# Stacking transfers that write every third partition instead of a block of sixteen

## The diff under test

Each of the twelve transfers writes 16 partitions, one for each of 16 channels. Before, slab k goes to partitions 16k to 16k + 15 of the cosine or the sine half. After, it goes to partitions k, k + 3, k + 6, ..., k + 45 of that half. q and k are permuted in the same way, and their products sum over these partitions. D is 48, KP is 3; Q[h] and K[h] have 2 * D = 96 rows.

```diff
                 for j, name in enumerate(("QC", "QS")):
                     seen(u, name)
                     for k in range(KP):
-                        r = D * j + 16 * k
-                        sp.dma_start(Q[h][r:r + 16, :, 0:BLK + UC], T[j][:, k, 0:BLK + UC]).then_inc(s_lq, 16)
+                        sp.dma_start(Q[h][D * j + k:D * (j + 1):KP, :, 0:BLK + UC], T[j][:, k, 0:BLK + UC]).then_inc(s_lq, 16)
                 for j, name in enumerate(("KC", "KS")):
                     seen(u, name)
                     for k in range(KP):
-                        r = D * j + 16 * k
-                        sp.dma_start(K[h][r:r + 16, :, 0:BLK], T[2 + j][:, k, 0:BLK]).then_inc(s_lk, 16)
+                        sp.dma_start(K[h][D * j + k:D * (j + 1):KP, :, 0:BLK], T[2 + j][:, k, 0:BLK]).then_inc(s_lk, 16)
```

## What the kernel has to compute

```python
# attention: B, H, S, D = 4, 8, 768, 48
mag = np.sqrt(a_re * a_re + a_im * a_im)
scale = np.minimum(mag, 0.999) / (mag + 1e-06)
a_re_n, a_im_n = (a_re * scale, a_im * scale)
for t in range(S):
    new_re = ar * S_re - ai * S_im
    new_im = ar * S_im + ai * S_re
    S_re, S_im = (new_re + k_t v_t^T, new_im)
    y[:, :, t] = einsum('bhd,bhde->bhe', q[:, :, t], S_re)
# first layer: 3072 tokens, 384 -> 2048 -> 384
h = x @ w_in
g = (a0 + a1 h + a2 h^2 + a3 h^3) / (1 + |b0| |h| + |b1| h^2 + 1e-6)
x = g @ w_out
# experts: 8, 384 -> 1024 -> 384, the best one for each token
out[mask] = gate_w[mask, None] * (np.maximum(x[mask] @ w1[e], 0) @ w2[e])
```

## Where the time went without the edit

| | us |
|---|---|
| median of 3 runs | 1293.63 |
| lowest and highest | 1292.81, 1294.15 |
| the profiled execution | 1296.16 |
| its span in the trace | 1294.4 |
| TensorE matmul busy | 1120.2 (87%) |
| VectorE busy | 641.2 (50%) |
| ScalarE busy | 559.0 (43%) |
| GpSimd busy | 164.5 (13%) |
| DMA queue of SyncE, share of 16 engines | 24.0% |

### Profiler output for the unedited kernel

One profiled execution on the slowest core, in us unless ns is written; L12 is line 12 of the kernel. 1 busy time (PEld: TensorE's weight loads), 2 busy tenths in 40 slices (PEclk: granted clock), 3 DMA queues, 4 the chain that ended last, 5 costly groups with the idle time before them and its releaser, 6 DMA issues.

```text
span 1294.4 us, 15939 instructions
## 1 busy us (share of the span) xinstructions
PE 1120.2 (87%) x5483; PEld 816.7 (63%) x5484; DVE 641.2 (50%) x1084; ACT 559.0 (43%) x760; POOL 164.5 (13%) x113
## 2 busy tenths in 40 slices
PE   0069899799899799899899899988389899999996
PEld 0068766566567467567567567544367788888884
DVE  4626368679679579669689545454111111111110
ACT  5333367577477477477487354554000000011110
POOL 3112012012112012012112000000000000000000
PEclk9999989999899899899899899999599999999999
DMA  9541711711811801801800900300252711111113
GB/s 286 87 79 37 98 32 37 91 39 38 124 24 37 130 20 38 131 17 37 123 25 1 186 4 1 116 1 19 80 207 92 251 34 36 36 35 35 35 36 115
DMA packets 53605, 92.22 MB, mean 71 GB/s; under 512 B 4755, under 2 KB 47780, under 8 KB 53152
## 3 DMA queue, kind: packets, MB, share of 16 engines
q1 hardware_dynamic: 37920, 55.97, 24.0%
q10 hardware_dynamic: 12096, 25.96, 5.7%
q0 software_dynamic: 3520, 9.47, 2.2%
HBM read 61.39 MB, written 12.42 MB: 57 GB/s over the span
## 4 chain that ended last, share of the span: by engine, by line
PE 61%; DVE 18%; issue 8%; DMA 6%; ACT 5%; SPq 1%; ACTq 0%; DVEq 0%; POOL 0%; POOLq 0%
PE PB L1317 15%; PE PB L1441 12%; PE PB L1451 11%; PE PB L1330 9%; PE PB L1236 3%; PE PB L1257 3%; DVE mw L1044 2%; DMA ST<-w 2%; PE PB L1272 2%; DVE mt L1045 2%; DMA ST<-tmp 2%; PE PB L1268 2%; DVE ST L837 2%; ACT mt L571 2%; PE PB L1404 1%
## 5 line engine op out<-in xcount | busy, mean ns | idle before, releaser
L1317 PE MATMUL PB<-xT,win_sb 128*128 128x384 f32 x768 | 279.4, 516 | 13.7 <-DVE mt L1047 13.6
L1330 PE MATMUL PB<-wout_sb,g_sb 128*128 128x392 f32 x768 | 268.1, 499 | 3.8 <-DVE g_sb L1055 3.8
L1317 PEld LDWEIGHTS PB<-xT,win_sb 128*128 128x128 f32 x768 | 150.9, 204 | 113.1 <-issue 17.7
L1330 PEld LDWEIGHTS PB<-wout_sb,g_sb 128*128 128x128 f32 x768 | 143.6, 192 | 100.0 <-DVE g_sb L1055 5.1
L1441 PEld LDWEIGHTS PB<-im_sb,ST 128*128 128x128 f32 x1488 | 176.5, 197 | 16.9 <-DMA ST<-w 8.4
L1441 PE MATMUL PB<-im_sb,ST 128*128 128x128 f32 x1488 | 177.4, 281 | 7.5 <-DMA ST<-w 6.3
L1451 PE MATMUL PB<-ST,tmp 128*128 128x384 f32 x496 | 165.4, 487 | 5.2 <-ACT tmp L571 5.2
L1451 PEld LDWEIGHTS PB<-ST,tmp 128*128 128x128 f32 x496 | 91.8, 190 | 63.5 <-issue 6.0
L571 ACT ACTIVATE tmp<-PB 128x512 f32<-128x512 f32 x31 | 18.5, 597 | 256.1 <-PE PB L1441 212.6
L571 ACT ACTIVATE mw<-PB,coef 128x768 f32<-128x768 f32 x64 | 57.6, 899 | 149.3 <-PE PB L1317 149.1
L1044 DVE SCALAR_TENSOR_TENSOR mw<-mw,coef,PB 128x768 f32<-128x768 f32 x64 | 64.4, 1007 | 103.7 <-ACT mt L571 103.7
(11 more groups left out here) (154 smaller groups left out, 1335.9 us busy)
## 6 DMA issues: line engine op xcount, KB each, us to landing
ST<-w ACTq DMA_DIRECT2D x16, 1536.0 KB, 10.1
ST<-tmp SPq DMA_DIRECT2D x48, 193.5 KB, 6.4
ST<-tmp SPq DMA_DIRECT2D x48, 192.0 KB, 12.4
re_sb<-xs SPq DMA_DIRECT2D x32, 193.0 KB, 2.3
re_sb<-re_t SPq DMA_DIRECT2D x8, 576.0 KB, 5.1
im_sb<-im_t SPq DMA_DIRECT2D x8, 576.0 KB, 6.9
k_sb<-k_t SPq DMA_DIRECT2D x8, 576.0 KB, 5.6
q_sb<-q_t SPq DMA_DIRECT2D x8, 576.0 KB, 7.6
```

Source lines behind the costliest of these rows:

```text
L1317: ins = mm(PB[:, B_H[i % 2], 0:BLK], win_sb[:, k, i * 128:(i + 1) * 128], xT[:, h, k, :], start=(k == 0), stop=(k == KT - 1))
L1330: ins = mm(PB[:, B_X2[t], 0:DM + E], g_sb[:, i % NG, t * 128:(t + 1) * 128], wout_sb[:, i, :], start=(i == 0), stop=(i == NF - 1))
```

## Expected

The prediction took the stacking's destination partitions as the limit, with TensorE waiting at unit starts. Later waits 27.5, first unit 8 and clock net 4 sum to 39.5 us, taken as 38: 1256 us, range 1245 to 1274.

## Measured

Change in run time: -2.8%.

| | before | after |
|---|---|---|
| median, us | 1293.89 | 1257.58 |
| lowest to highest, us (4 runs each) | 1292.81 to 1295.09 | 1255.89 to 1259.65 |
| span of the profiled execution, us | 1294.4 | 1255.8 |
| TensorE matmul busy, us | 1120.2 | 1109.3 |
| DMA queue of SyncE, share of 16 engines | 24.0% | 20.5% |

The ratio is 0.972, with a 95% interval of 0.9703 to 0.9737. The same 53,605 packets with 92.22 MB are moved as before.

The account below looks back on a forecast made before the run.

Parts of the forecast that it names:

- The limit: Stacking transfers: the destination, sixteen neighbouring partitions, holds them at 118 GB/s, against 282 for opening loads on all 128 partitions.
- The gain in rate: Stacking transfers: spreading each write over 46 partitions makes them 1.5 to 1.7 times as fast.
- The later waits: TensorE's six later waits at unit starts for the last stacking transfer, 27.5 us together, all go.
- The first unit: TensorE's wait in the first unit: 8 of 16.8 us go; the rest is issue and latency.
- Clock and new waits: Per unit 0.4 to 2 us more from the clock, less new mid-unit waits from VectorE and ScalarE: about 4 us net.
- The forecast other side: Stacking: a cost per packet raised by scattered partitions; 100 GB/s, landings 3.5 us later, 1321 us; slower by over 0.2%: 0.05.
- the net remainder: The clock's gain less new waits in mid-unit, about 4 us net over the units.

## Afterwards

### Why the prediction was right

The main cause, as measured: the destination partitions set the rate of the stacking transfers, and TensorE stood waiting for the last of them at seven of eight unit starts. With rows in steps of three a unit's twelve transfers take 15.9 us and not 22.4, and TensorE's waits there fall from 44.3 to 10.2 us.

- The limit. The forecast took sixteen neighbouring partitions as what held the transfers at 118 GB/s, as the opening loads, on all 128 partitions, moved 282 with the DMA engines at a share of 0.97 against 1.11. That held. With the same packets and issues, only the destination rows moved, the kernel took 1281.7 us with the cosine half in steps of three, 1262.9 with the sine half, 1257.6 with both and 1252.2 with steps of two within blocks of 32 partitions. Count partitions in groups, four neighbours and the four that lie 32 further on. The order follows the most rows that fall on one such group (4 in a block, 3 in the cosine half, 2 in the sine half and with steps of two). It does not follow the spread, which was 46 partitions in both halves and 31 with steps of two. It does not follow the number of groups that a transfer reaches either: that is eight for the cosine half in steps of three and eight with steps of two, at 132 to 134 and 200 to 216 GB/s. The Trainium skill, page "SBUF — State Buffer", section "Door 1: The DMA port swizzle", gives the map of partitions to ports by which these groups were counted, four neighbours and the four 32 further on; the traces agree. It also says that partitions 0 to 31 and 0 to 63 reach the same eight ports; here sixteen rows spread over 31 and over 61 partitions took 13.95 and 13.75 us. Its figure of about 109 GB/s for partitions 0 to 15, with which the forecast said that the rows agree, lies 8% under the 118 measured.
- The gain in rate. The forecast was 1.5 to 1.7 times, from the wider spread. This term was too large: the stacking became 1.41 times as fast (22.4 / 15.9). What fell short is the cosine half, whose twelve groups of four fold onto eight, so that three of sixteen rows meet on the fullest. Changed alone it took only 1.3 us off the 22.4, and the sine half 5.0.
- The later waits. All six (27.5 us) were to go, since 1.4 times was enough. They went, with 0.4 us to spare at the third unit start, where the forecast rates would have left 1.4 to 3.1 by the same reckoning (22.4 less the wait of 6.1, less 22.4 / 1.5 or 22.4 / 1.7). The thin margin didn't cost anything. The forecast also spoke of a wait at each of the eight unit starts; there were seven, as at the second TensorE had 0.4 us of idle time, ended by ScalarE.
- The first unit. Of its wait of 16.8 us 8 were to go, and 6.5 did (to 10.2), short for the same reason; with steps of two, 8.5 went.
- Clock and new waits. The forecast was 0.4 to 2 us per unit from the clock, less new waits in mid-unit, 4 us net. The net size was met, 4.5 us: the span fell by 38.6 us and these waits by 34.1. But that is partly luck, as it didn't come up where it was forecast. Up to the last unit start the span shrank by 33.4 us, 0.7 less than the waits did. The last two stages behind that start, with no stacking in them, gave 5.2, of which 1.5 in the expert stage, which was to stay. An estimated 2.8 of the 5.2 is the slow stretch behind the last stall: the granted clock was 0.50 for four microseconds and 0.79 for the next four, and is 1.00 there now. Behind the six later stalls the granted clock was 0.50 to 0.59 for four microseconds, after 3.1 to 6.1 us of idle time, and is 1.00 without the stall. By these clocks that is worth an estimated 11.6 us, the top of the forecast's 2 us per unit. Yet TensorE's busy time fell by 10.9 us in all, and by only 4.5 ahead of the last unit start, as slow stretches stand elsewhere instead: in the second unit, for one, busy time rose from 86.4 to 89.1 us, with the clock at 0.50 shortly ahead of the third unit start. What places those isn't shown. Against the 10.9 stand 6.4 us of idle time that came up elsewhere, 5.0 of it one new wait for ScalarE.

The sum of 39.5 us, taken as 38, met 36.3 in the medians and 38.6 in the spans; the terms for the first unit and for the net remainder were off by 1.5 and 0.5 us in opposite directions. The forecast other side, a dearer packet on scattered partitions, didn't show: the DMA share stayed at 1.05 to 1.11 while the rate rose.

### What to carry to other kernels

When a transfer inside on-chip memory keeps the DMA engines busy at a low rate, compare its rate with that of a transfer over all 128 partitions, and count how many of its destination rows fall on the same group of partitions; if the rows may be permuted, as they may in a contraction, choose the step so that the fullest group gets the fewest, which need not be the widest step. Price it by the wait that it ends: here 1.41 times the rate was just enough for six of seven waits, and the further step to 2 of 16 rows everywhere brought 2 us of stacking per unit, of which only the first unit had a wait left to shorten, by 2.0 us. That kernel took 5.4 us less all the same, and most of the rest goes with the clock: TensorE's busy time for the same matmuls was 3.7 us less, at a mean granted clock of 0.971 and not 0.966. A stall can cost a slow clock behind it as well, but don't count all of that as a gain: slow stretches turned up elsewhere, and the mean granted clock rose only from 0.959 to 0.966.

### What was not expected of the hardware

A stall had covered another one. At the jump back of the loop over the units, ScalarE's queue stands still for 5.5 us with nothing that releases it (the chain of waits after; start, duration, what):

```profile
426.54 0.03 issue
426.57 0.04 ACTq L308
426.62 5.54 issue
432.15 0.07 ACTq L308
```

Its next operation then starts after 6.0 us of idle time, and TensorE, which had started the unit at 424.66, waits for it:

```profile
435.08 0.90 PE L1234 MATMUL PB<-ident,ST 96*128 96x96 f32 x4 [4.96 <-ACT knat L569]
```

Before, ScalarE stood idle for 3.5 us at the same place, until 447.92, while TensorE waited for the stacking until 447.89, and it cost nothing. With all rows in steps of two within blocks of 32, the wait for ScalarE is 4.0 us and this unit takes 94.7 us (419.34 to 514.02). In the one run with steps of four in the first 64 partitions TensorE starts the unit with 1.1 us of idle time, ScalarE stands idle for 3.5 us, and the unit takes 88.5 us (423.90 to 512.36). TensorE's wait for ScalarE is short there, and the clock is higher (TensorE's wait, then the unit with steps of two and with steps of four):

```profile
430.57 0.55 PE L1239 MATMUL PB<-ident,ST 96*128 96x96 f32 x4 [1.11 <-ACT knat L574]
419.34:514.02 94.68, 89.36 (x413) 60.45 (x413) 73.65 (x119) 63.81 (x84) 16.17 (x8) 0.96 0.28 64
423.90:512.36 88.46, 85.99 (x412) 58.79 (x412) 72.64 (x118) 62.42 (x83) 15.97 (x8) 1.00 0.25 56
```

So of the 6.2 us between these two units 3.4 is TensorE's busy time, at a granted clock of 1.00 and not 0.96, and the rest is idle time, mainly these waits. The kernel with steps of four had come to this unit 4.6 us behind the other and gains 3.0 more in the next, again at 1.00 against 0.96; by the spans it ends 5.5 ahead. Why the clock differs and what holds the queue at the jump stays open.
